# Turning blocks 1 to 15 of the first MLP's input with VectorE squares and a DRAM scratch

### What is the reference?

```python
x = taps_mix(x, softmax(weight_gen))   # (2, 4096, 192) -> (8192, 192): 7 causal taps, 8 heads of 24
h = x @ moe_w_in                       # 192 -> 2048
x = (h - tanh(h)) @ moe_w_out          # 2048 -> 192
h = x @ moe2_w_in                      # 192 -> 2048
P = a[0] + a[1] * h + a[2] * h**2 + a[3] * h**3
Q = 1 + abs(b[0]) * abs(h) + abs(b[1]) * h**2
out = (P / (Q + 1e-6)) @ moe2_w_out    # 2048 -> 192
```

### Which lines change?

Block 0 is turned as before. For blocks 1 to 15, `turn` leaves TensorE. VectorE transposes the 32x32 squares of `mix_sum` into `mixed_t` in four instructions of 128x192, one behind each of chunks 1 to 4 of the first loop of the second half (behind chunks 5 and 6 in iteration 0). SyncE stores `mixed_t` (384 KB) to a DRAM scratch, waits until the last up product of the first MLP is done, and loads it back in eight transfers of 64 KB, in pieces of 512 bytes, with the squares at their places. They land in `in_lo` and `mid_rest`, both in SBUF. The split's copies move from chunk 0 to chunk 4 of the second loop on ScalarE and its subtractions to chunk 5 on VectorE, and they read SBUF in place of PSUM. ScalarE no longer waits for `in1_ready` in the middle of the second loop. `taps_centre` moves from chunk 4 to 5. The tokens of a block lie in another order, so the store of a block's result becomes four transfers in pieces of 768 bytes.

```diff
...
@@ -78,7 +80,8 @@
         tap_stat = sb("tap_stat", [P, 3, TPB * H])
         prod = sb("prod", [P, 2, TPB * D])
         mix_sum = sb("mix_sum", [P, TPB * D])
-        mixed = sb("mixed", [P, TPB * D])
+        mixed_t = sb("mixed_t", [P, TPB * D])
+        turned_rows = nc.dram_tensor("turned_rows", [P, TPB * D], F32).ap()
         res = sb("res", [P, TPB * D])
 
         g1 = sb("g1", [P, G_SLOTS, TB])
...
@@ -169,8 +173,7 @@
             total, product = mix_sum[:, own], prod[:, k % 2, own]
             if j == MIX_STEPS - 1:
                 eng.wait_ge(step, base + j)
-                wait(eng, turned, blk)
-                eng.tensor_tensor(mixed[:, own], total, product, ALU.add).then_inc(finished, 1)
+                eng.tensor_tensor(total, total, product, ALU.add).then_inc(finished, 1)
                 return
             if j % 2 == 0 and j > 0:
                 eng.wait_ge(step, base + j)
@@ -179,7 +182,7 @@
             if j == 0:
                 eng.wait_ge(taps_ready, blk + 1)
                 eng.wait_ge(block_in, block_loads(blk))
-                wait(eng, finished, blk)
+                wait(eng, turned, blk)
             if k >= 3:
                 eng.wait_ge(step, base + 2 * k - 3)
             n_heads = (tokens.stop - tokens.start) * H
@@ -203,6 +206,10 @@
             eng.wait_ge(up_hi_ready[i], pieces + 1)
             eng.tensor_tensor(up_tail_lo[i][:, cols], raw[:, 1, cols], up_tail_hi[i][:, cols].bitcast(F32),
                               ALU.subtract).then_inc(done or up_ready[i], 1)
+
+        def by_token(tile):
+
+            return tile.rearrange("p (a t i) -> p t a i", t=TPB, i=SQ)
 
         block = ctx.enter_context(nc.Block())
 
@@ -244,13 +251,30 @@
             def body(n):
                 if known(n, 2, NB + 2):
                     sp.wait_ge(res_ready, n - 1)
-                    sp.dma_start(out_runs[:, bass.ds((n - 2) * (TPB * D), TPB * D)], res[:, :]).then_inc(stored, 16)
+                    for t in range(TPB):
+                        sp.dma_start(out_runs[:, bass.ds(((n - 2) * TPB + t) * D, D)].rearrange("(a i) d -> i a d", i=SQ),
+                                     res[t * SQ:(t + 1) * SQ, :].rearrange("i (a d) -> i a d", d=D)).then_inc(stored, 16)
                 if known(n, 0, NB - 2):
                     sp.wait_ge(mixed_ready, n + 2)
                     load(n + 2)
+                if known(n, 0, NB - 1):
+                    sp.wait_ge(turned, n + 2)
+                    sp.dma_start(turned_rows, mixed_t[:, :]).then_inc(turned_stored, 16)
+                    sp.wait_ge(hid1_ready, (n + 1) * NC)
+                    sp.wait_ge(turned_stored, 16 * (n + 1))
+                    for b_ in range(D // SQ):
+                        squares = turned_rows[:, b_ * P:(b_ + 1) * P].rearrange("(a j) x -> j a x", j=SQ)
+                        if b_ < P // SQ:
+                            sp.dma_start(in_lo[0][b_ * SQ:(b_ + 1) * SQ, :].bitcast(F32).rearrange("j (a x) -> j a x", x=P),
+                                         squares).then_inc(in1_landed, 16)
+                        else:
+                            for first in (0, D1):
+                                row = first + b_ * SQ - P
+                                sp.dma_start(mid_rest[row:row + SQ, :].rearrange("j (a x) -> j a x", x=P),
+                                             squares).then_inc(in1_landed, 16)
 
             iterations(sp, body)
-            sp.wait_ge(stored, 16 * NB)
+            sp.wait_ge(stored, 16 * TPB * NB)
 
         @block.gpsimd
         def _(pool):
@@ -305,10 +329,17 @@
                 nc.scalar.copy(up_tail_hi[i][:, :], raw[:, 1, :]).then_inc(up_hi_ready[i], 1)
                 nc.scalar.copy(up_hi[i][:, :], raw[:, 0, :]).then_inc(up_hi_ready[i], 1)
 
+            def input_high_0():
+                act.wait_ge(turned, 1)
+                nc.scalar.copy(by_token(in_hi[0][:, :]),
+                               hid[:, 2, :].rearrange("p (t a i) -> p t a i", t=TPB, i=SQ)).then_inc(split1_hi, 1)
+                nc.scalar.copy(by_token(in_tail[0][0:D1, :]),
+                               hid[0:D1, 3, :].rearrange("p (t a i) -> p t a i", t=TPB, i=SQ)).then_inc(split1_hi, 1)
+
             def input_high(blk):
-                act.wait_ge(turned, blk + 1)
-                nc.scalar.copy(in_hi[0][:, :], hid[:, 2, :]).then_inc(split1_hi, 1)
-                nc.scalar.copy(in_tail[0][0:D1, :], hid[0:D1, 3, :]).then_inc(split1_hi, 1)
+                act.wait_ge(in1_landed, blk * LANDED)
+                nc.scalar.copy(in_hi[0][:, :], in_lo[0][:, :].bitcast(F32)).then_inc(split1_hi, 1)
+                nc.scalar.copy(in_tail[0][:, :], mid_rest[:, :]).then_inc(split1_hi, 1)
 
             def first_high(n, half, cc):
                 i = n * NC + half * HALF + cc
...
@@ -373,7 +404,7 @@
                             act.wait_ge(abs_done, j + 1)
                             nc.scalar.activation(quad[:, jj % W_SLOTS, :], lin[:, jj % A_SLOTS, :], ACT.Identity,
                                                  bias=slope[:, 0:1], scale=slope[:, 1:2]).then_inc(slope_ready, 1)
-                        if half == 1 and cc == 0 and has1(n + 1):
+                        if half == 1 and cc == 4 and has1(n + 1):
                             input_high(n + 1)
                         if has1(n) and has2(n - 1) and cc == 0:
                             first_high(n, half, HALF - 1)
@@ -385,8 +416,6 @@
                             act.wait_ge(ln_done, j)
                             if 1 <= cc <= 2 and has1(n):
                                 act.wait_ge(g1_ready, n * NC + half * HALF + 3 + 2 * cc)
-                                if half == 1 and has1(n + 1):
-                                    act.wait_ge(in1_ready, n + 2)
                             elif 1 <= cc < HALF - 1 or last(n):
                                 act.wait_ge(g2_ready, j - 2)
                             nc.scalar.activation(reciprocal_of(n - 1, jj - 1), lin[:, jo, :], ACT.Exp,
...
@@ -491,10 +521,6 @@
                             else:
                                 wait(pe, num_ready, (n - 1) * NC + c - 1)
                             up(1, c, hid[:, cc % 2, :], hid2_ready)
-                        if half == 1 and cc == 0 and has1(n + 1):
-                            pe.wait_ge(g1_ready, n * NC + HALF + 7)
-                            pe.wait_ge(mixed_ready, n + 2)
-                            turn(mixed)
                         if last(n) and half == 0 and cc < LAG2:
                             down2_chunk(n - 2, NC - LAG2 + cc)
                         if last(n) and (cc >= LAG2 or half == 1) or has2(n - 1) and cc == HALF - 1 and not last(n):
@@ -504,12 +530,32 @@
 
         @block.vector
         def _(dve):
+            def input_low_0():
+                dve.wait_ge(split1_hi, 1)
+                nc.vector.tensor_tensor(by_token(in_lo[0][:, :]), hid[:, 2, :].rearrange("p (t a i) -> p t a i", t=TPB, i=SQ),
+                                        by_token(in_hi[0][:, :].bitcast(F32)), ALU.subtract)
+                dve.wait_ge(split1_hi, 2)
+                nc.vector.tensor_tensor(by_token(in_tail[0][D1:P, :]),
+                                        hid[0:D1, 3, :].rearrange("p (t a i) -> p t a i", t=TPB, i=SQ),
+                                        by_token(in_tail[0][0:D1, :].bitcast(F32)), ALU.subtract).then_inc(in1_ready, 1)
+
             def input_low(blk):
                 dve.wait_ge(split1_hi, 2 * blk + 1)
-                nc.vector.tensor_tensor(in_lo[0][:, :], hid[:, 2, :], in_hi[0][:, :].bitcast(F32), ALU.subtract)
+                nc.vector.tensor_tensor(in_lo[0][:, :], in_lo[0][:, :].bitcast(F32), in_hi[0][:, :].bitcast(F32),
+                                        ALU.subtract)
                 dve.wait_ge(split1_hi, 2 * blk + 2)
-                nc.vector.tensor_tensor(in_tail[0][D1:P, :], hid[0:D1, 3, :], in_tail[0][0:D1, :].bitcast(F32),
+                nc.vector.tensor_tensor(in_tail[0][D1:P, :], mid_rest[D1:P, :], in_tail[0][D1:P, :].bitcast(F32),
                                         ALU.subtract).then_inc(in1_ready, 1)
+
+            def squares(blk, t):
+
+                if t == 0:
+                    dve.wait_ge(mixed_ready, blk + 1)
+                    wait(dve, in1_landed, (blk - 1) * LANDED)
+                turning = nc.vector.transpose(mixed_t[:, :].rearrange("p (b t i) -> p t b i", t=TPB, i=SQ)[:, t, :, :],
+                                              mix_sum[:, t * D:(t + 1) * D].rearrange("p (b i) -> p b i", i=SQ))
+                if t == TPB - 1:
+                    turning.then_inc(turned, 1)
 
             def taps_centre(blk):
                 dve.wait_ge(taps_in, 16 * blk + 16)
...
@@ -580,7 +626,7 @@
 
             def result(n):
                 dve.wait_ge(down2_done, (n - 1) * NC)
-                wait(dve, stored, 16 * (n - 2))
+                wait(dve, stored, 16 * TPB * (n - 2))
```

(32 more changed lines are left out.)

### What does the profiler show before the change?

One profiled execution on the slowest core, in us unless ns is written; L12 is line 12 of the kernel. 1 busy time (PEld: TensorE's weight loads), 2 busy tenths in 40 slices (PEclk: granted clock), 3 DMA queues, 4 the chain that ended last, 5 costly groups with the idle time before them and its releaser, 6 DMA issues.

```text
span 1313.0 us, 20487 instructions
## 1 busy us (share of the span) xinstructions
PE 1259.5 (96%) x6016; PEld 1069.2 (81%) x6016; DVE 1157.2 (88%) x1770; ACT 1199.4 (91%) x1940; POOL 977.1 (74%) x712
## 2 busy tenths in 40 slices
PE   1989999999999999999999999999999999999987
PEld 1668888888888888888888888888888888888765
DVE  6989988889998888988888998888989888898798
ACT  2479999999999999999999999999999999999987
POOL 5688797877879777788877878887787978744533
PEclk9999999999999999999999999999999999999989
DMA  8311000000100101010010101001010010000000
GB/s 191 100 34 34 1 28 20 12 33 12 33 0 12 33 12 33 0 45 0 12 33 12 33 0 33 13 12 33 12 33 0 12 33 12 1 1 13 1 12 13
DMA packets 12256, 31.57 MB, mean 24 GB/s; under 512 B 1220, under 2 KB 7490, under 8 KB 11712
## 3 DMA queue, kind: packets, MB, share of 16 engines
q1 hardware_dynamic: 11936, 31.19, 7.8%
q10 hardware_dynamic: 288, 0.00, 0.0%
HBM read 24.89 MB, written 6.29 MB: 24 GB/s over the span
## 4 chain that ended last, share of the span: by engine, by line
PE 89%; DVE 7%; POOL 1%; issue 1%; DMA 1%; ACT 0%; SPq 0%; DVEq 0%; POOLq 0%
PE acc L437 24%; PE hid L410 9%; PE hid L411 9%; PE hid L412 9%; PE hid L413 8%; PE hid L414 8%; PE acc L419 4%; PE acc L418 4%; PE acc L422 4%; PE acc L420 4%; PE acc L421 4%; DVE work L577 1%; DVE work L663 1%; DVE work L564 1%; DVE hid L571 1%
## 5 line engine op out<-in xcount | busy, mean ns | idle before, releaser
L272 POOL TENSOR_TENSOR g_lo<-g,g_hi 128x512 fp32r<-128x512 f32 x256 | 335.9, 1336 | 172.3 <-ACT g_hi L317 171.0
L287 POOL TENSOR_TENSOR work<-work 128x512 f32<-128x512 f32 x256 | 332.7, 1300 | 140.2 <-ACT work L374 137.8
L437 PE MATMUL acc<-down,work 128*128 128x192 f32 x2048 | 378.8, 328 | 7.6 <-DVE work L577 7.6
L437 PEld LDWEIGHTS acc<-down,work 128*128 128x128 f32 x2048 | 343.5, 190 | 38.9 <-DVE work L577 20.9
L410 PE MATMUL hid<-in_hi,up_hi 128*128 128x512 f32 x512 | 239.2, 467 | 13.4 <-DVE g L613 5.0
L613 DVE TENSOR_TENSOR g<-hid,g 128x512 f32<-128x512 f32 x256 | 174.7, 689 | 58.5 <-ACT g L346 57.2
L659 DVE TENSOR_TENSOR work<-work,hid 128x512 f32<-128x512 f32 x256 | 174.6, 682 | 56.9 <-ACT work L370 55.3
L374 ACT ACTIVATE work<-work,slope 128x512 f32<-128x512 f32 x256 | 208.0, 812 | 0.0
L412 PE MATMUL hid<-in_hi,up_lo 128*128 128x512 f32 x512 | 203.7, 398 | 0.0
L411 PE MATMUL hid<-in_lo,up_hi 128*128 128x512 f32 x512 | 203.5, 398 | 0.0
L413 PE MATMUL hid<-in_tail,up_tail_hi 128*128 128x512 f32 x512 | 203.3, 397 | 0.0
(11 more groups left out here) (75 smaller groups left out, 2041.0 us busy)
## 6 DMA issues: line engine op xcount, KB each, us to landing
x_rows<-in_x SPq DMA_DIRECT2D x14, 960.0 KB
out<-res SPq DMA_DIRECT2D x16, 384.0 KB, 2.3
work<-in_moe_w_in SPq DMA_DIRECT2D x2, 1024.0 KB, 11.3
work<-in_moe_w_in SPq DMA_DIRECT2D x4, 512.0 KB, 14.2
taps<-in_weight_gen SPq DMA_DIRECT2D x16, 112.0 KB, 2.0
work<-in_moe_w_out SPq DMA_DIRECT2D x1, 1536.0 KB, 23.8
down<-in_moe_w_out SPq DMA_DIRECT2D x1, 1536.0 KB, 10.3
x_rows<-in_x SPq DMA_DIRECT2D x1, 768.0 KB
```

The costliest lines, as they stand in the source:

```text
L272: nc.gpsimd.tensor_tensor(g1_lo[:, cc, :], g1[:, cc % G_SLOTS, :], g1_hi[:, cc, :].bitcast(F32), ALU.subtract).then_inc(lo1_ready, 1)
L287: nc.gpsimd.tensor_tensor(quad[:, jj % W_SLOTS, :], quad[:, jj % W_SLOTS, :], lin[:, jj % A_SLOTS, :], ALU.mult).then_inc(q_ready, 1)
L437: mm = nc.tensor.matmul(acc2[:, t // 2, t % 2 * D:(t % 2 + 1) * D], acts[:, t * P:(t + 1) * P], down2[:, c, :], start=(c == 0 and t % 2 == ...
```

### What were the times without the change?

| | |
|---|---|
| profiled execution | 1314.82 us, span 1313.0 us |
| mean granted TensorE clock | 0.997 |
| TensorE (PE) busy | 1259.5 us, 96% |
| ScalarE (ACT) busy | 1199.4 us, 91% |
| VectorE (DVE) busy | 1157.2 us, 88% |
| GpSimd (POOL) busy | 977.1 us, 74% |
| chain that ended last, by engine | PE 89%, DVE 7%, POOL 1%, DMA 1% |
| transposes of the blocks, lines 403 and 405 | 128 matmuls, 20.2 us busy |
| DMA queues | 31.57 MB, mean 24 GB/s |

### What happened to the run time?

New time over old: 1.0591, so slower.

The changed kernel takes 1390.59 us (median of 4 runs, 1389.14 to 1392.02) against 1313.14 us for the kernel before in the same comparison: a ratio of 1.0591, 95% interval 1.0577 to 1.0604, 77 us slower. The profiled execution has a span of 1390.2 us.

The account below looks back on a forecast made before the run. The prediction took TensorE as the bound, busy for all 310 us at full clock between 480 and 790 us. Its sum was 1313.9 - 13.0 + 1.8, about 1302.7 us, with a range of 1299 to 1309 us.

Parts of the forecast that it names:

- TensorE sets the pace, and 0.87 us per turn come off: Between 480 and 790 us TensorE is busy all 310 us; each turn removed from its row saves about 0.87 us.
- The gain of 13 us: Fifteen turns taken off TensorE, at about 0.87 us each, give 13 us off the end.
- No other engine becomes the limit: Between 480 and 790 us ScalarE is busy 296.5 us and VectorE 275.6 us of 310; added work lies mostly beside the path.
- The split costs the same when it moves: ScalarE does the same copies later, four iterations using 3.5 of 13.5 us slack; no charge for VectorE's subtractions.
- The transposes on VectorE: Four of 192 columns, 0.26 us each, 1.05 us together, where VectorE waits 58.5 us in front of subtractions.
- The named risk, a round trip of 16 us: DRAM round trip takes 16 us or more, not 6; ScalarE stalls about 3 us per block in the copies, TensorE behind it.
- The slower outcome that the prediction named, 1346 us: With the slow DRAM round trip, 1313.9 - 13 + 45, about 1346 us; slower by over 0.2% had chance 0.07.
- Iteration 0: Short second loop: loads queue behind the next block's, ScalarE and VectorE stand behind them; 1.5 us charged once.
- The last result's four stores: At the kernel's end, the last result's four stores are charged 0.3 us.

### Why was the prediction wrong?

It said 1302.7 us (1299 to 1309), faster with a chance of 0.88. The kernel took 1390.6 us against 1313.1 us before.

**The main cause.** The split of each next block, two subtractions on VectorE, was moved from the start of a loop to its sixth chunk, where VectorE is the engine that TensorE waits for next; and there its second subtraction, which used to read PSUM and now reads two SBUF tiles, is held by GpSimd's mixing instruction. It takes 2.24 us and not 0.69 us. TensorE then stands still for 3.35 us in each of 13 blocks, and its clock is at half for 3.4 or 6.8 us around and behind the end of that gap. A block goes from 77.90 to 83.19 us. Shown from both sides: with that one subtraction left out of the changed kernel it took 1334.5 us, 56 us less; and the kernel before, with only two such subtractions added at this place, went from 1313.4 to 1371.7 us without any scratch, transposes on VectorE or new order of tokens. The hold alone, taken away by moving GpSimd's mixing steps by one chunk, was worth 39 us in either kernel.

**TensorE sets the pace, and 0.87 us per turn come off: right.** In the kernel with the split and GpSimd's steps moved, TensorE is 0.87 us ahead behind the place of the turn. The gain of 13 us was there and was spent again in each block.

**No other engine becomes the limit: this step failed.** The prediction took the slack from busy shares, 13.5 us for ScalarE in 310 us, and set 3.5 us against it. Shares say nothing of the place. In the trace of before VectorE finishes activations 0.12 us ahead of the down product that reads them, in the stretch where the split was to go. That is the whole room. Two subtractions of 0.7 us added there to the kernel before, held by nothing, cost 1.4 us per block and 19.5 us in all (1332.9 us). An engine at 88% can be on time by a tenth of a microsecond once per block. ScalarE's copies were not free in their new place either: in the changed kernel VectorE waits 0.97 us for ScalarE behind them, and the down product ahead of the gap starts 0.42 us later than before.

**The split costs the same when it moves: this step failed too, and is the larger half.** The prediction priced the moved copies and put the subtractions at nothing, though both of their operands now lie in SBUF. From PSUM the tail's subtraction took 684 ns. With both operands in SBUF it took 2.24 us beside a 128x768 instruction of GpSimd in blocks 2 to 14, and 0.69 us in blocks 1 and 15, beside none. The Trainium skill says in "GPSIMD Engine Reference", section "Specifications", that GpSimd's SBUF interfaces are shared with VectorE and that there is contention with VectorE instructions that have two SBUF inputs; the traces agree, with 0.69 us against 2.24 us. No run has this subtraction with one operand in PSUM at the same place, but the traces hold a close pair. The split's other subtraction, of 128x512, comes some 0.5 to 0.65 us after the start of the same 128x512 GpSimd instruction in the kernel before, with one input in PSUM (first two lines), and in the kernel with the split in chunk 1 and GpSimd's steps moved, with both in SBUF (last two):

```profile
1067.62 1.31 POOL L287 TENSOR_TENSOR work<-work 128x512 f32<-128x512 f32 x1 [1.91 <-ACT work L374]
1068.26 0.68 DVE L509 TENSOR_TENSOR in_lo<-hid,in_hi 128x512 fp32r<-128x512 f32 x1
...
937.29 1.31 POOL L311 TENSOR_TENSOR work<-work 128x512 f32<-128x512 f32 x1
937.81 1.34 DVE L544 TENSOR_TENSOR in_lo<-in_lo,in_hi 128x512 fp32r<-128x512 f32 x1
```

It takes 0.68 us in one and 1.34 us in the other, where it ends 0.55 us after GpSimd's. In the whole trace of before, 826 two-input instructions of VectorE with one input in PSUM began while a GpSimd instruction was running, and the longest took 0.75 us. So it is the second input in SBUF that exposes them; neither the starting partition nor an output over an input does, since the added subtraction that was held wrote elsewhere and the 128x512 one starts at partition 0.

**The clock was left out of the sum.** It had been at full, and the prediction had no term for what an idle TensorE does to it. In the changed kernel the granted clock was at 0.50 (1.2 GHz) from 994 to 1000 us, behind 3.35 us of idling, and it fell in this way in each of 13 blocks. With only GpSimd's steps moved the gap was 1.80 us in every block, and the clock stayed at 1.00 in some blocks (79.7 us) and fell in others (81.2 us). In gaps of 1.1 to 1.2 us it stayed at full.

**The transposes on VectorE: near enough.** Forecast 0.26 us each, measured 0.36 us; they stand in VectorE's idle time, and throughout their loop TensorE's starts in the changed kernel keep their distance to those of before.

**The named risk, a round trip of 16 us: it did not happen.** In the steady state ScalarE never waits for the loads. The store lands in 2.3 us and each load in 1.9 us. The slower outcome that the prediction named, 1346 us, had neither the mechanism nor the size of what happened.

**Iteration 0: right in kind, too small.** Forecast 1.5 us, measured about 5.9 us (11.2 us to the first result, less 5.3 us for iteration 1). The store lands after 4.4 us, behind the next block's loads, and SyncE needs 3.6 us to issue the eight loads, one after another; ScalarE waits 7.4 us and TensorE 6.5 us. The last result's four stores cost 1.0 us, forecast 0.3 us.

**What stays open.** With the split in chunk 1 and GpSimd's mixing steps out of its way the kernel still took 1340.8 us, 27.6 us above the kernel before. About 7 us are iteration 0 and the end; the rest is 1.7 us per block, in a wait of 1.17 us for VectorE and some of 0.1 to 0.5 us. Two instructions of VectorE with both inputs in SBUF were still held in each block, a subtraction of the split (1.34 us and not 0.69 us) and, behind GpSimd's step in its new place, a step of the rational function (2.0 us and not 0.69 us). The transposes, the round trip and the split in chunk 1 do not by themselves make this loss: the one block that has them all, while GpSimd mixes nothing and no taps are centred, took 77.52 us against 77.90 us before. How the 1.7 us divide between the holds and the centring of the taps was not separated; the first subtraction of that centring, moved from chunk 4 to 5, is held as well, at 1.07 us and not 0.39 us. Whether an order without any hold exists, in which the change would pay, is not known.

### What carries over to other kernels?

Before work is moved on an engine that is not the bottleneck, read in the timeline how long before its use each result is ready in the new place, and take the smallest distance, not the engine's busy share: here it was 0.12 us at a share of 88%. When an operand of a VectorE instruction goes from PSUM to SBUF, look at what GpSimd runs beside it, and add up to one GpSimd instruction to its price (here 1.55 us, beside one of 1.8 to 2.3 us). A gap in a TensorE stream that was full costs more than its length once the clock follows it down (here 1.4 us more for a gap of 1.8 us, in half of the blocks).

### What did the runs show of the hardware that I had not expected?

- A VectorE subtraction of 64x512 with two SBUF inputs took 0.69 us alone and 2.24 us when it came 0.6 us after GpSimd had started a 128x768 addition: it ended 0.55 us after that. GpSimd pays too: the addition took 2.33 us and not 1.82 us beside VectorE's subtraction in front, and the 128x512 product behind it 1.72 us and not 1.29 us.
- The loss is set by how the two happen to lie: in chunk 1 the same two subtractions took 1.33 and 1.94 us. Whatever the start, each held instruction of 512 columns ended 0.55 us after the GpSimd instruction that held it: 13 of 2.24 us, 14 of 1.33 us, 13 of 1.94 us and 13 of 2.0 us.
- With one of its two inputs in PSUM, no instruction of VectorE was held: 826 began beside a running GpSimd instruction in the kernel before, and none took more than 0.75 us.
- Gaps of the same 1.80 us were followed by a granted clock of 1.00 in some blocks and by a fall in others, 1.4 us apart in the block's time. Behind gaps of 2.42 us, with the split in chunk 1, the clock fell in 9 of 13 blocks, behind gaps of 3.35 us in all 13, and behind gaps of 1.1 to 1.2 us in none.
